# Two gated MLPs after pooled attention: the order of the split-precision products of the two token halves

### What is the reference?

```python
# attention over 2 x 8 heads, 1152 keys, head size 64; queries averaged in pairs (576 per head)
q_pool = q.reshape(B, H, S // 2, 2, D).mean(axis=3)
attn = softmax(scale * q_pool @ k.T);  x = attn @ v          # 1152 tokens x 512

# first MLP, 512 -> 2048 -> 512
h = x @ w_in
g = np.maximum(h, 0.0) + np.log1p(np.exp(-np.abs(h)))        # softplus
x = g @ w_out

# second MLP, 512 -> 2 x 1536 -> 512
xn = x / np.sqrt(np.mean(x * x, axis=-1, keepdims=True) + 1e-06) * rms_g
g, val = xn @ w_gate, xn @ w_val
out = (g / (1.0 + np.exp(-g)) * val) @ w_out
```

### What does the change do?

The loop over the two halves that held the low weights' matmuls is joined with the loop before it. For a weight block the six matmuls were, with A and B for the halves: high·A, highxlow·A, high·B, highxlow·B, low·A, low·B. They are now: high·A, highxlow·A, low·A, high·B, highxlow·B, low·B. The matmuls, their operands, their number, and the last one of a product stay as they were; within each half the three are summed in the same order as before.

```diff
                         for half in range(2):
                             mm(dst[:, half], wh, x_h[:, half], start=start, stop=False)
                             mm(dst[:, half], wh, x_l[:, half], start=False, stop=False)
-                        for half in range(2):
                             done = mm(dst[:, half], wl, x_h[:, half], start=False, stop=stop)
                     if sem is not None:
                         done.then_inc(sem.sem, 1)
```

### Where does the old version spend its time?

The page is one execution under the profiler, slowest core; times in us unless marked ns, Lnnn a source line. Parts: engine busy times, 40 slices in busy tenths (PEclk is TensorE's granted clock), DMA queues, the critical chain, the costliest instruction groups (busy, mean ns, idle before and its releaser), DMA issues.

```text
span 700.0 us, 12405 instructions
## 1 busy us (share of the span) xinstructions
PE 684.3 (98%) x5056; PEld 672.0 (96%) x5056; DVE 389.2 (56%) x572; ACT 370.8 (53%) x620; POOL 348.9 (50%) x370
## 2 busy tenths in 40 slices
PE   7999999999999999999999999999999999999998
PEld 6988998999999989999999999999999999999997
DVE  4989999999989874342127545203442315545401
ACT  4877887888788884553234333323553324433320
POOL 5787776766777422444334434443444342534440
PEclk9999999999999999999999999999999999999999
DMA  7427426071533121322222232324222231322221
GB/s 172 121 51 169 101 70 162 9 170 37 134 90 81 61 61 46 91 76 90 86 83 63 89 91 77 91 90 143 91 76 90 76 91 46 106 91 78 89 62 67
DMA packets 28920, 62.47 MB, mean 89 GB/s; under 512 B 3776, under 2 KB 4416, under 8 KB 28864
## 3 DMA queue, kind: packets, MB, share of 16 engines
q1 hardware_dynamic: 27344, 58.96, 31.0%
q10 hardware_dynamic: 1520, 2.72, 1.2%
HBM read 59.31 MB, written 2.36 MB: 88 GB/s over the span
## 4 chain that ended last, share of the span: by engine, by line
PE 86%; DVE 6%; POOL 3%; ACT 2%; DMA 1%; issue 1%; SPq 0%; POOLq 0%; DVEq 0%
PE ps L753 20%; PE ps L751 20%; PE ps L750 20%; PE ps L696 8%; PE ps L683 7%; PE ps L673 5%; PE ps L674 5%; DVE prob L495 3%; PE ps L706 1%; POOL kt L289 1%; DVE big_lo L502 1%; DMA q_raw<-in_qT 1%; DVE o_t L525 1%; DMA k_raw<-in_kT 1%; POOL q_sum L271 1%
## 5 line engine op out<-in xcount | busy, mean ns | idle before, releaser
L328 POOL TENSOR_TENSOR w_lo<-k_raw,w_hi 128x512 fp32r<-128x512 f32 x136 | 177.9, 1309 | 269.4 <-ACT w_hi L346 269.1
L750 PE MATMUL ps<-xt_hi,w_hi 128*128 128x288 f32 x640 | 178.3, 293 | 0.7 <-DVE o_t L531 0.7
L751 PE MATMUL ps<-xt_lo,w_hi 128*128 128x288 f32 x640 | 177.9, 294 | 0.0
L753 PE MATMUL ps<-xt_hi,w_lo 128*128 128x288 f32 x640 | 137.0, 295 | 0.0
L346 ACT CAST w_hi<-k_raw 128x512 fp32r<-128x512 f32 x136 | 83.5, 614 | 96.9 <-PE ps L753 93.9
L751 PE MATMUL ps<-big_lo,w_hi 128*128 128x288 f32 x448 | 124.5, 294 | 0.0
L750 PE MATMUL ps<-big_hi,w_hi 128*128 128x288 f32 x448 | 124.3, 292 | 0.0
L750 PEld LDWEIGHTS ps<-xt_hi,w_hi 128*128 128x128 f32 x640 | 120.2, 188 | 0.9 <-issue 0.8
L751 PEld LDWEIGHTS ps<-xt_lo,w_hi 128*128 128x128 f32 x640 | 120.2, 188 | 0.1
L495 DVE TENSOR_SCALAR_CACHE_REDUCE prob<-ps 128x1152 f32<-128x1152 f32 x72 | 97.5, 1354 | 19.8 <-PE ps L674 16.6
L352 ACT CAST big_hi<-ps 128x512 fp32r<-128x512 f32 (+1 forms) x144 | 88.5, 641 | 28.4 <-PE ps L683 26.9
(11 more groups left out here) (69 smaller groups left out, 896.1 us busy)
## 6 DMA issues: line engine op xcount, KB each, us to landing
k_raw<-in_w_stream SPq DMA_DIRECT2D x136, 256.0 KB, 2.5
k_raw<-in_kT SPq DMA_DIRECT2D x31, 288.0 KB, 4.5
q_raw<-in_qT SPq DMA_DIRECT2D x30, 288.0 KB, 5.9
v_raw<-in_v SPq DMA_DIRECT2D x16, 288.0 KB, 6.5
out_x<-prob ACTq DMA_DIRECT2D x8, 288.0 KB, 2.3
q_raw<-in_qT SPq DMA_DIRECT2D x2, 224.0 KB, 5.0
k_raw<-in_kT ACTq DMA_DIRECT2D x1, 288.0 KB, 3.7
q_raw<-in_qT SPq DMA_DIRECT2D x2, 64.0 KB, 3.9
```

The source lines that it names most:

```text
L328: g.tensor_tensor(w_lo[:, s, :], w_raw[:, s, :], w_hi[:, s, :].bitcast(F32), ALU.subtract).then_inc(w_ready.sem, 1)
L750: mm(dst[:, half], wh, x_h[:, half], start=start, stop=False)
L751: mm(dst[:, half], wh, x_l[:, half], start=False, stop=False)
L753: done = mm(dst[:, half], wl, x_h[:, half], start=False, stop=stop)
```

### What were the times without the change?

| | before |
|---|---|
| median of 3 runs | 703.15 us |
| lowest, highest run | 699.92, 703.23 us |
| profiled execution, its own time | 702.08 us |
| its span in the profile | 700.0 us |
| TensorE matmuls: busy, instructions | 684.3 us (98%), 5056 |
| TensorE weight loads: busy, instructions | 672.0 us (96%), 5056 |
| VectorE, ScalarE, GpSimd busy | 56%, 53%, 50% |
| chain that ended last, TensorE's share | 86% |
| lines 750, 751, 753 in that chain | 20%, 20%, 20% |
| granted TensorE clock | full in all 40 slices |

### What was predicted before the run?

The prediction took TensorE to bound the MLPs; 1088 steps changing kind at 0.00 us each summed to 0 us, with signals and other engines unmoved. It forecast 702.5 us, range 699 to 706 us.

### Did it help?

Run time went up by 0.95%.

The kernel after takes 708.07 us (median of 4 runs, 707.64 to 708.12) where the kernel before takes 701.53 us (4 runs, 699.48 to 703.23). The ratio is 1.0095, with a 95% interval of 1.0070 to 1.0121: slower by about 0.9%. The medians differ by 6.5 us; the profiled executions, with spans of 705.6 us and 700.0 us, differ by 5.6 us. Ratios in this text are estimates from all the timed runs of a comparison, so they can differ in the last digits from the quotient of the two medians.

The account below looks back on a forecast made before the run.

Parts of the forecast that it names:

- TensorE bounds the MLPs: From 630 to 690 us, TensorE's matmuls and weight loads are both busy for all of the 60.00 us.
- the time is the number of matmuls times the distance of their starts: In the MLPs, 60.00 us over 457 matmuls is 0.131 us each; only that distance can move the time.
- no other engine and no signal moves the end: Signals hang on the last matmul as before, and no other engine sees an end that moved.
- weight loads are neither skipped nor added: Line 751 keeps line 750's weights, yet its 640 matmuls each have a 188 ns load; a switch changes no load.
- the sum: Over the 544 weight blocks, 1088 steps change kind, each at a difference of 0.00 us, so 0 us.
- each kind of step: Low to high, high to low, same weights with same bank or other bank: all 0.13 us between matmul starts.
- The way in which it could end slower: In the MLPs' weight blocks, a switch of weights costs up to 10 ns: 11 us for 1088, about 714 us.
- the bound of the prediction's own text: Stamps resolve 10 ns; 1088 switches of weights times 0.010 us is 11 us.
- a chance of 0.8 for no change: Whole kernel: within 0.5% 0.8, against faster by over 0.5% 0.09 and slower by over 0.5% 0.11.

### Why was the prediction wrong?

The main cause: the change reads the token halves in the order A A A B B B where it was A A B B A B (A and B are the first and second 288 tokens). With that order the six matmuls of a weight block take 800.0 ns from start to start where they took 790.0 ns; this is called the pace below. For 544 blocks that is 5.4 of the 5.6 us by which the profiled executions differ, at a full granted clock, with the same number of matmuls and weight loads. It shows most clearly in the kernel before with that one order changed: weights, banks and the order of high and low parts kept, the halves read A A A B B B (so that two of the six products take the other half's tokens), it took 707.55 us instead of 701.65 us (ratio 1.0079, 1.0064 to 1.0094).

The orders that ran, by the halves they read, with the pace in the profiled execution of each:

| token halves read | kernel | pace, ns | ratio to before |
|---|---|---|---|
| A A B B A B | before | 790.0 | 1 |
| A A B B A B | sums go to banks A A A B B B | 790.0 and 780.0 | 1.0001 |
| A A B B A B | high weights only | 790.0, one stretch 806.7 | 0.9994 |
| A A B B A B | high.A, low.A, high.B, low.B, highxlow.A, highxlow.B | 790.0 and 780.0 | 0.9992 |
| A A B B A B | second half read 128 bytes earlier | 790.0 | 1.0011 |
| A A A B B B | after | 800.0 | 1.0095 |
| A A A B B B | high weights only | 800.0 | 1.0091 |
| A A A B B B | low.A and low.B side by side | 800.0 | 1.0085 |
| A A A B B B | weights, banks, high and low parts as before | 800.0 | 1.0079 |
| A B A B A B | weights as before | 799.9 | 1.0074 |
| A B A B A B | four switches of the weights | 799.9 | 1.0070 |

Point by point:

- That TensorE bounds the MLPs, and that the time is the number of matmuls times the distance of their starts, was right. PE stays busy for all of 60.00 us from 630 to 690 us, and 452 matmuls touch that window where 457 did.
- That no other engine and no signal moves the end was right: the pace explains the difference of the spans to 0.2 us.
- That weight loads are neither skipped nor added was right: the matmuls of high weights by low tokens from the token tiles have 640 loads of 188 ns before and after.
- The step that failed is the sum. The prediction priced each kind of step (switch of weights, same bank, other bank) by one pair of start stamps, found 0.13 us for all, and added up 1088 differences of 0.00 us, so it put the change of the order at nothing; the order was worth 10.0 ns for a weight block, 5.4 us for 544. First, stamps of 10 ns can't carry this: the real change is 10 ns for six matmuls, 1.7 ns for one. Differences have to be read from long stretches. Second, the steps don't have prices that add up. Kernels with two or four switches of weights, with none between high and low, and with banks that change at every step or at every third all took 800 ns. The step from high·A to highxlow·A (same weights, bank and half; the like for B) stayed as it was, and yet it took 130.1 ns before and 133.1 ns after, in the mean over the undisturbed stretches of the MLPs. Nor is it a price for each change of the half: A A A B B B has two for a block, A A B B A B four and A B A B A B six, and the middle one is the quickest. As far as these orders show, what counts is the order of the six reads as a whole.
- The way in which it could end slower was named, with 714 us, but by the wrong mechanism: a cost for each switch between high and low weights. An order with four such switches and the halves as before ran at 701.16 us against 701.65 us, and the order after without low weights at 708.50 us against 702.29 us. So the switches don't cost the time.
- The range of 699 to 706 us was narrower than the bound of the prediction's own text, 11 us from the resolution of the stamps. Rows too coarse for the effect don't support a chance of 0.8 for no change.

There was a sign to read before the run. In the same program other matmuls show what one costs. From the profile of the kernel before, the timeline of two long rows of value products (attention weights by values; start in us, duration, instruction), with 256 columns and with 320:

```profile
256.35 0.28 PE L696 MATMUL ps<-big_hi,vv 128*128 128x256 f32 x1
256.47 0.28 PE L696 MATMUL ps<-big_lo,vv 128*128 128x256 f32 x1
256.59 0.28 PE L696 MATMUL ps<-big_hi,vv 128*128 128x256 f32 x1
256.71 0.28 PE L696 MATMUL ps<-big_lo,vv 128*128 128x256 f32 x1
...
263.70 0.31 PE L696 MATMUL ps<-big_hi,vv 128*128 128x320 f32 x1
263.85 0.31 PE L696 MATMUL ps<-big_lo,vv 128*128 128x320 f32 x1
264.00 0.31 PE L696 MATMUL ps<-big_hi,vv 128*128 128x320 f32 x1
264.14 0.31 PE L696 MATMUL ps<-big_lo,vv 128*128 128x320 f32 x1
264.29 0.31 PE L696 MATMUL ps<-big_hi,vv 128*128 128x320 f32 x1
```

They stand 120 ns and (264.29 - 263.70) / 4 = 147 ns apart. Half way between, as an estimate, 288 columns would stand 133.5 ns apart, or 801 ns for six. The kernel before ran at 790.0 ns, so its order already had something that ordinary rows of matmuls lack, and a new order could lose it. After the change it runs at that ordinary pace.

Why the order of the halves counts stays open. It doesn't fix the pace alone: with A A B B A B the profiled executions show 790.0 ns, in some stretches 780.0 and in one 806.7, slower than the 800 ns of the other orders. Banks, weights, the order of high and low parts, and a different place of the halves modulo 256 bytes are excluded by the runs as causes. Only three orders of the halves were tried, and no run shows where in TensorE or in the memory the time goes.

### What carries over to other kernels?

Where TensorE is busy without a gap, its pace is a quantity of its own: count matmuls in long windows, or take the distance of starts over many of them, and compare it with what other rows of matmuls in the same program show for their width. The order in which a run of matmuls reads its moving operand can be worth about 1% with everything else equal, and it can't be had by adding prices of single steps. So an order that runs quicker than the ordinary pace is worth keeping, and a reordering that looks free is to be measured.

### What did the runs show of the hardware?

- The pace locks, by which is meant that it holds one value from one interruption to the next. In one program, with the same repeated instructions, it stood at 790.0 ns for some 90 us, then at 780.0 ns for some 210 us, then at 790.0 ns for some 100 us. In another it stood at 806.7 ns and then at 790.0 ns. Each time it changed only where the few matmuls that add up the squares for the RMS, and a wait of about 0.2 us before them, had broken the regular order. In the profiled executions it was so only with halves read A A B B A B; the six kernels with other orders held 800 ns in all stages.
- The timed runs suggest that the locks fall out differently from execution to execution. The 89 runs with halves read A A B B A B took 699.31 to 705.10 us, and the 19 runs of the kernel before on one chip alone 699.62 to 705.04 us; the 16 runs with A A A B B B took 707.23 to 708.96 us. Of the eight with A B A B A B six took 707.48 to 708.40 us and two 704.90 and 705.47 us, so that order may not hold 800 ns in every execution. Only one execution of each kernel was profiled, so this isn't shown.
- The ordinary pace fits a plain rule in these traces, for 256 to 320 columns. At 2.4 GHz (a granted clock of 1.00 throughout) 120 ns are 288 cycles for 256 columns, 800 ns / 6 are 320 cycles for 288 columns, and 147 ns are 353 cycles for 320 columns: 32 or 33 cycles more than the columns. It doesn't hold for the transposes of line 683, which have 128 columns and stand 109 ns (the median of their steps) or 262 cycles apart. The Trainium skill, "TensorE: Matmul & The Clock Gate", section "Back-to-back issue gap", gives N / 2.4 + 2.5 ns (N the number of columns) for the isolated gap at the full clock, which would be 122.5 ns for 288 columns as an estimate, and 131 ns at 512 columns for a stream with weight loads. The traces here don't agree with either: they show 131.7 ns before and 133.3 ns after at 288 columns, each matmul with a weight load of its own, and the 147 ns at 320 columns are more than the 131 ns given for 512, a width that didn't run here. For these operands the measured numbers decide.
- Which weights come one after the other made no difference that shows in the time: with one weight matrix for a block or two, in orders with two switches or four, the time followed the order of the halves alone.
